# Routing and expert stages on one core: the first expert's stage gets its own visit tables and VectorE order, the first search shorter ends, and two weight quarters wait for the gather

## The chip, the cores and the metric

One core of a Trainium2 chip runs the whole program. The metric is the device time of one execution in microseconds (us), the median of three runs. The profile is of one further execution, and its times are counted from the start of its span.

## What is computed

The program does an attention-like recurrence over 3,072 tokens of 320 values, then sends every token to one of eight experts with room for 384 tokens each, and passes the result through a gated product:

```python
order = np.argsort(-(x @ w_gate).flatten())      # all (token, expert) pairs, best first
for idx in order:
    tok, e = idx // E, idx % E
    if assigned[tok] >= 0 or counts[e] >= cap:    # cap = 3072 // 8 = 384
        continue
    assigned[tok] = e; counts[e] += 1
for e in range(E):                                # E = 8
    h = np.maximum(x[assigned == e] @ w1[e], 0)   # 320 -> 1024
    out[assigned == e] = h @ w2[e]                # 1024 -> 320
return ((out @ w_a) * (out @ w_b)) @ w_out        # 320 -> 1536 -> 320
```

## The kernel before

**The first part** (until about 166 us) is the recurrence; it leaves the rows `xs` in HBM and the gate values `logit`, 24 tiles of 128 tokens by 8 experts, in SBUF. The change doesn't touch it.

**Which expert fills first.** The kernel finds one expert at a time. Each token proposes its best expert (`highest`, `weigh_rest`, `propose_rest`; one-hot in `ohc`), the score becomes a key (`keys`), and a search of `ROUNDS` = 11 rounds finds the key from which on an expert is full. One round of the first search is: VectorE compares all keys with 15 candidates (`compare`, tile `cmp`), TensorE counts (`count_tiles`), VectorE tests (`is_full`), TensorE spreads the answer (`spread`), VectorE picks the digit (`narrow`). Beside it VectorE splits one part of the gated product's weights a round (`low_second`, `low_rest`). Then `give` marks the chosen tokens, `filled` names the expert (`name_expert`, semaphore `expert_known`, on which SyncE starts the expert's weights) and makes `memberb`; TensorE sums it (`ranks`), VectorE turns it into slots (`places`, four `one_hot`), TensorE adds these up (`slots`), and `rows` writes the token numbers `idx_g`, with which GpSimd gathers three tiles of 128 rows into `xg`.

**An expert's stage** (`turn`) is, on TensorE: `up(k,f)` for f = 0 to 7 (8 matmuls of 384 columns each, in `psA`, `psB`), `down(k,f)` for f = 0 to 4 (8 matmuls each), `down_ends` (the downs 5 to 7 sorted by output), `pair_first` and `pair(k,g)` for g = 0 to 11 (16 matmuls, a and b of the gated product), and `project(k,g)` (9 matmuls of 320 columns) behind `pair(k,g+1)`. `up(k+1,0)` and `up(k+1,1)` stand ahead of the last `project`. Every fp32 operand is split into a high and a low part: ScalarE writes the high part, VectorE subtracts for the low one. For the weights these are `high_parts(k,q)` and `low_parts(k,q)`, q = 0 to 3 for the quarters, of which q = 0 holds f = 0 and 1, q = 1 holds 2 and 3 and so on; for `w_out` `high_out(q)` and `low_out(q)`; for the gathered rows `columns` and `low` (`x1_hi`, `x1_lo`); for the hidden values ScalarE's Relu and `h_low`; in the gated product ScalarE's copy `a_sb` and cast `ab_hi`, VectorE's `multiply(g)` and `rest_of(g)`. `project(k,g)` waits for `rest_of(g)`, `pair(k,g+1)` for `multiply(g-1)`.

**The next search runs inside the stage.** For k = 0 to 5 the search for expert k+1 is spread over stage k. On TensorE it consists of short visits: tables (`up_at`, `down_at`, `ends_at`, `pair_at`, `project_at`) say before which matmul of which block a visit stands: `c(r)` counts for round r, `b(r)` adds up what `tally(r)` made of it, then `total`, `ranks`, `slots`. On VectorE `tally(r)` and `narrow(r)` stand in a written order between `h_low`, `multiply` and `rest_of`. Engines work strictly in order, so a visit whose input isn't there holds everything behind it.

**The first stage** (k = 0) has more to do than the others: quarters 2 and 3 of its weights are split in it (`SPLIT_EARLY`), and so is `w_out` in four quarters, whose raw data lie in the buffers `xg` and `o_sb`. SyncE issues, in this order: the four quarters of the first expert (`weights(0)`: four DMAs each, two raw buffers in turn), the four of `w_out`, then `weights(1)` and so on. GpSimd starts the gather for expert 1 when all of `w_out` is split.

**Ahead of the first stage** VectorE does `low_parts(0,0)`, `low_parts(0,1)`, `low_rest(1,1)`, `leave_full`, `leave_out`, and then `low` of the three gathered tiles mixed with the next proposal. Of each tile, ScalarE first widens it (`widen` copies 64 columns, so that the third block of 128 is whole), then TensorE transposes three blocks (`turn_tile`), ScalarE takes the high part (`columns`), VectorE the low part (`low`). `up(0,0)` waits for all three low parts.

## Time and profile before

| | |
|---|---|
| median of 3 runs | 847.12 us (846.85 to 848.1) |
| the profiled execution | 850.41 us, of which its span is 848.7 us |
| TensorE matmul, busy | 772.6 us (91% of the span), 5728 instructions |
| TensorE weight load | 727.8 us (86%) |
| VectorE | 633.7 us (75%), 1839 instructions |
| ScalarE | 288.6 us (34%) |
| GpSimd | 150.4 us (18%) |
| mean granted clock of TensorE | 0.963 of full speed |

In the page's slices each digit is the busy share of a fortieth of the span (21.2 us) in tenths, and 9 is 90% or more. The granted clock is given in tenths of 2.4 GHz, so 5 is 1.2 GHz. TensorE's busy times overlap, since a matmul begins before the one before it has ended.

### The profile page before, as it was taken

Reading aid. Unit: us, or ns where it says so; the run is one execution under the profiler, and the core shown is the slowest. Engines: PE = TensorE matmul, PEld = TensorE weight load, DVE = VectorE, ACT = ScalarE, POOL = GpSimd, SP = SyncE. Lnnn points to the kernel's source line nnn. Section 1 sums busy time; section 2 is a strip of 40 time slices with the busy share of each in tenths; the row PEclk is TensorE's granted clock in tenths of the full one; section 3 lists DMA queues with packets and bytes.
Section 4 is the critical chain, followed back from the end, with each engine's and each line's share of the span. In section 5 each row is a group of like instructions: output and inputs, shape, how many; then the busy total and the mean of one; then the engine's idle time right before and its main releaser. Section 6 shows DMA issues by size and latency. Waiting matters only on the chain.

```text
span 848.7 us, 16472 instructions
## 1 busy us (share of the span) xinstructions
PE 772.6 (91%) x5728; PEld 727.8 (86%) x5728; DVE 633.7 (75%) x1839; ACT 288.6 (34%) x522; POOL 150.4 (18%) x201
## 2 busy tenths in 40 slices
PE   0999999742699999999999999999999999999996
PEld 0999999631699989998998899999989999999995
DVE  7699999888878887797788778877877883364321
ACT  4334344321333432252234224322522352243322
POOL 6565556301000110011011001100110010011001
PEclk9999999855799999999999999999999999999998
DMA  3777668403301400230032005002300230130000
GB/s 110 232 225 206 201 213 239 142 0 99 107 24 46 138 24 2 70 92 23 0 94 81 8 0 159 24 0 66 93 24 0 69 98 30 55 92 24 1 1 24
DMA packets 51696, 66.63 MB, mean 79 GB/s; under 512 B 6448, under 2 KB 42304, under 8 KB 51648
## 3 DMA queue, kind: packets, MB, share of 16 engines
q1 hardware_dynamic: 37424, 50.31, 19.8%
q10 hardware_dynamic: 11856, 7.87, 3.1%
q0 software_dynamic: 2368, 7.88, 2.9%
q8 instruction: 22, 0.36, 0.2%
q14 instruction: 26, 0.21, 0.1%
HBM read 57.88 MB, written 8.16 MB: 78 GB/s over the span
## 4 chain that ended last, share of the span: by engine, by line
PE 52%; DVE 17%; DMA 4%; issue 3%; ACT 2%; SPq 1%; POOL 1%; DVEq 0%; POOLq 0%; ACTq 0%
PE acc L901 19%; PE psB L901 16%; PE psA L901 15%; DMA w_raw<-in_w_dram 4%; DVE w_lo L1398 2%; DVE ab L1479 2%; DVE w_lo L1394 1%; DVE cmp L1223 1%; DVE ab_lo L1485 1%; DVE at_slot L1374 1%; DVE w_hi L1396 1%; PE psT L1008 1%; ACT a_sb L1197 1%; DVE x_lo L1424 1%; PE psT L1022 1%
## 5 line engine op out<-in xcount | busy, mean ns | idle before, releaser
L901 PE MATMUL psA<-x_hi,wa 128*128 128x384 f32 x480 | 133.9, 341 | 0.0
L901 PE MATMUL psB<-x_hi,wb 128*128 128x384 f32 x480 | 131.3, 337 | 0.0
L1479 DVE TENSOR_TENSOR ab<-a_sb,psB 128x384 f32<-128x384 f32 x96 | 53.0, 552 | 71.1 <-ACT a_sb L1197 64.3
L1197 ACT COPY a_sb<-psA 128x384 f32<-128x384 f32 x96 | 46.1, 480 | 172.1 <-PE psB L901 172.1
L869 POOL DMA_INDIRECT xg<-xs_dram,idx_g x24 | 26.3, 1097 | 438.5 <-DVE idx_g L1388 433.6
L901 PE MATMUL psB<-x_lo,wb 128*128 128x384 f32 x288 | 98.7, 343 | 0.0
L901 PE MATMUL psA<-x_lo,wa 128*128 128x384 f32 x288 | 97.3, 338 | 0.0
L901 PEld LDWEIGHTS psB<-x_hi,wb 128*128 128x128 f32 x480 | 87.4, 188 | 0.0
L901 PE MATMUL acc<-wo_hi,ab_hi 128*128 128x320 f32 x276 | 87.3, 316 | 0.0
L901 PE MATMUL acc<-wo_lo,ab_hi 128*128 128x320 f32 x276 | 86.7, 314 | 0.0
L901 PE MATMUL acc<-wo_hi,ab_lo 128*128 128x320 f32 x276 | 85.6, 310 | 0.0
L901 PEld LDWEIGHTS psA<-x_hi,wa 128*128 128x128 f32 x480 | 85.4, 188 | 0.0
L1190 ACT CAST ab_hi<-ab 128x384 fp32r<-128x384 f32 x94 | 48.3, 513 | 77.3 <-DVE ab L1479 77.3
L1485 DVE TENSOR_TENSOR ab_lo<-ab,ab_hi 128x384 fp32r<-128x384 f32 x94 | 52.2, 555 | 15.1 <-ACT ab_hi L1190 13.9
L881 POOL DMA_INDIRECT out_dram<-o_sb,idx_s x24 | 25.6, 1069 | 188.9 <-ACT o_sb L1144 184.0
L901 PEld LDWEIGHTS psB<-x_lo,wb 128*128 128x128 f32 x288 | 54.2, 188 | 0.0
L901 PEld LDWEIGHTS psA<-x_lo,wa 128*128 128x128 f32 x288 | 54.1, 188 | 0.0
L901 PEld LDWEIGHTS acc<-wo_lo,ab_hi 128*128 128x128 f32 x276 | 52.0, 188 | 0.0
L901 PEld LDWEIGHTS acc<-wo_hi,ab_lo 128*128 128x128 f32 x276 | 51.9, 188 | 0.0
L901 PEld LDWEIGHTS acc<-wo_hi,ab_hi 128*128 128x128 f32 x276 | 51.9, 188 | 0.0
L1223 DVE SCALAR_TENSOR_TENSOR cmp<-key,round_at,steps_of 128x384 bf16<-128x384 f32 x78 | 48.3, 619 | 2.8
L478 PE MATMUL psO<-toks,prob 128*128 128x96 f32 x384 | 49.0, 282 | 0.4 <-DVE prob L598 0.4
(277 smaller groups left out, 1771.8 us busy)
## 6 DMA issues: line engine op xcount, KB each, us to landing
w_raw<-in_w_dram SPq DMA_DIRECT2D x32, 320.0 KB, 3.8
w_raw<-in_w_dram SPq DMA_DIRECT2D x32, 256.0 KB, 3.1
toks<-in_tok_dram SPq DMA_DIRECT2D x24, 324.0 KB, 3.4
qks<-in_qk_dram SPq DMA_DIRECT2D x48, 160.0 KB
w_raw<-in_w_dram SPq DMA_DIRECT2D x64, 64.0 KB, 3.2
gate<-in_tok_dram SPq DMA_DIRECT2D x6, 640.0 KB, 4.9
xs_dram<-y ACTq DMA_DIRECT2D x24, 160.0 KB, 3.5
qst<-in_qk_dram ACTq DMA_DIRECT2D x48, 60.0 KB
```

What stands on the lines that cost most here:

```text
L478: last = pe.matmul(psO[:, h * DA:h * DA + NP_], prob[n][:, h, :], toks[b][:, H * D + h * DA:H * D + h * DA + NP_], start=True, stop=True)
L869: pool.indirect_dma_start(out=xg[:, t, 0:DM], out_offset=None, in_=xrows, in_offset=bass.IndirectOffsetOnAxis(ap=idx_g[:, t:t + 1], axis=0 ...
L881: pool.indirect_dma_start(out=out, out_offset=bass.IndirectOffsetOnAxis(ap=idx_s[:, t:t + 1], axis=0), in_=o_sb[:, t, :], in_offset=None). ...
L901: last = pe.matmul(ps, w, x, start=start, stop=stop)
L1008: last = pe.matmul(psG, cmp[:, js, :].rearrange("p j i -> p (j i)"), ohc[:, js, :].rearrange("p j e -> p (j e)"), start=(n == 0), stop=(n ...
L1022: pe.matmul(psM, ones[:, :], part_at[:, :, :].rearrange("p i e -> p (i e)"), start=True, stop=True).then_inc(sm["counted"], 1)
L1190: act.copy(to[:, :], ab[g % 2][:, :]).then_inc(sm["ab_hi_ready"], 1)
L1197: act.copy(a_sb[g % 2][:, :], psA[g % 2][:, 0:CAP]).then_inc(sm["a_copied"], 1)
L1223: dve.scalar_tensor_tensor(out=cmp[:, :, :], in0=key[lv][:, :].unsqueeze(2).broadcast_to([P, TILES, 16]), scalar=round_at[:, r, 15:], in1= ...
L1398: dve.tensor_tensor(w2_lo[q][:, :, :], w2_raw[n][:, :, 0:2 * P], f32(w2_hi[q][:, :, 0:2 * P]), ALU.subtract).then_inc(sm["w_lo_done"], 1)
L1479: dve.tensor_tensor(ab[g % 2][:, :], a_sb[g % 2][:, :], psB[g % 2][:, 0:CAP], ALU.mult).then_inc(sm["ab_done"], 1)
L1485: dve.tensor_tensor(of[1][of[2]][:, :], ab[g % 2][:, :], f32(of[0][of[2]][:, :]), ALU.subtract).then_inc(sm["ab_ready"], 1)
```

## The change

Six things are edited. (1) The first search's proposal is shorter (`propose_first`): no clamp, the one-hot written straight into `ohc`, and only the high half of the key ahead of the first comparison; `low_half` stands behind it. (2) Ends of a search: `give` and `filled` write bf16 results straight from the reduction; `give` of the first search multiplies `ohc`; `filled` of the first search drops `newly`, and that of the others names the expert behind `memberb`. (3) Quarters 2 and 3 of the first expert's weights are issued when the second gathered tile has landed. (4) Of the first three tiles, the first two blocks are transposed without waiting for `widen`, and `up(0,0)` becomes `first_up`, whose five matmuls with `x1_hi` come ahead of the three with `x1_lo`. (5) `low_parts(0,1)` goes behind the search's `keys`, `low_rest(1,1)` into the stage. (6) In the first stage all visits stand elsewhere, VectorE has an order of its own, the `w_out` quarters and weight quarters are split at other points, two `turn_tile` go behind their `project`, and the gather for expert 1 waits for three quarters of `w_out`, not four.

```diff
-SPLIT_EARLY = {1: 2, 2: 3}
-WO_EARLY = 4
+SPLIT_EARLY = {0: 2, 3: 3}
+WO_EARLY = {6: 0, 7: 1}
...
                 at_least(sp, sm["w_split"], k * Q + q - 1)
+                if isinstance(k, int) and k == 0 and q == 2:
+                    sp.wait_ge(gathered[T - 2], 16)
...
         gather(0)
-        pool.wait_ge(sm["wo_split"], Q)
+        pool.wait_ge(sm["wo_split"], Q - 1)
...
+            else:
+                pe.wait_ge(gathered[t], 16 * (k + 1))
             for j in range(3):
+                if j == 2 and ps is not psT:
+                    pe.wait_ge(sm["xg_wide"], T * k + t + 1)
...
-        pe.wait_ge(sm["x1_ready"], T)
-        up(0, 0)
-        up(0, 1)
+        def first_up():
+            c, ps = slice(0, P), psA[0][:, 0:CAP]
+            pe.wait_ge(sm["w_split"], 1)
+            pe.wait_ge(sm["x1_hi_ready"], T)
+            for j in range(2):
+                pe.matmul(ps, w1_hi[0][:, j, c], x1_hi[:, j, :], start=(j == 0), stop=False)
+                pe.matmul(ps, w1_lo[0][:, j, c], x1_hi[:, j, :], start=False, stop=False)
+            pe.matmul(ps, w1_hi[0][:, 2, c], x1_hi[:, 2, :], start=False, stop=False)
+            pe.wait_ge(sm["x1_ready"], T)
+            for j in range(3):
+                last = pe.matmul(ps, w1_hi[0][:, j, c], x1_lo[:, j, :], start=False, stop=(j == 2))
+            last.then_inc(sm["up_done"], 1)
+        first_up()
+        up(0, 1, {6: lambda: count(1, 0)})
...
+            if early:
+                up_at = {2: {6: b(0)}, 4: {2: c(1)}, 6: {0: c(2)}, 7: {5: c(3)}}
+                down_at = {1: {2: b(1)}, 3: {2: b(2)}, 4: {4: b(3)}}
+                ends_at = {10: c(4), 17: b(4)}
+                pair_at = {0: {6: c(5)}, 1: {0: b(5)}, 2: {8: c(7)}, 3: {8: c(8)}, 4: {8: c(9), 15: b(9)}, 5: {6: b(10)},
+                           6: {10: lambda: ranks(p)}, 7: {11: lambda: slots(p, 0)},
+                           8: {1: lambda: slots(p, 2), 9: lambda: slots(p, 3)}}
+                project_at = {0: {0: c(6), 8: b(6)}, 1: {0: b(7)}, 2: {0: b(8)}, 3: {8: c(10)}, 4: {8: lambda: total(p)},
+                              6: {4: lambda: slots(p, 1)}}
...
-                    if beside and 8 <= g < 8 + T:
+                    if beside and 8 <= g < 8 + T and not (early and g < 7 + T):
                         turn_tile(k + 1, g - 8)
...
                 project(k, g, project_at.get(g, {}))
+                if early and 8 <= g < 7 + T:
+                    turn_tile(k + 1, g - 8)
...
-                if early and g < Q - 1:
-                    high_out(g + 1)
+                if early and g in (2, 4):
+                    high_out(g // 2 + 1)
...
+        def propose_first():
+            highest(logit)
+            step(dve.tensor_tensor(weight[:, :, :], first[:, :, :], tb(tie8[:, :]), ALU.mult))
+            step(dve.tensor_reduce(wmax[:, :], weight[:, :, :], AX.X, ALU.max))
+            step(dve.tensor_tensor(ohc[:, :, :], weight[:, :, :], eb(wmax[:, :]), ALU.is_equal))
+            high_half()
+            step(dve.tensor_copy(key[0][:, :], halfi[:, 0, :]))
+            compare(0)
...
-            step(dve.tensor_reduce(newtie[:, :], given[:, :, :].rearrange("p j e -> p e j"), AX.X, ALU.add))
-            dve.tensor_copy(mine[:, :], newtie[:, :]).then_inc(sm["given_ready"], 1)
+                dve.tensor_reduce(mine[:, :], given[:, :, :].rearrange("p j e -> p e j"), AX.X, ALU.add
+                                  ).then_inc(sm["given_ready"], 1)
...
-            step(dve.tensor_tensor(newly[:, :], now_full[:, :], was_full[:, :], ALU.subtract))
-            name_expert(p, newly[:, :])
-            step(dve.tensor_tensor(lm[:, :, :], given[:, :, :], tb(newly[:, :]), ALU.mult))
-            step(dve.tensor_reduce(member[:, :], lm[:, :, :], AX.X, ALU.max))
-            dve.tensor_copy(memberb[:, :], member[:, :]).then_inc(sm["member_ready"], 1)
+            at_first = isinstance(p, int) and p == 0
+            if not at_first:
+                step(dve.tensor_tensor(newly[:, :], now_full[:, :], was_full[:, :], ALU.subtract))
+            new = (now_full if at_first else newly)[:, :]
+            if at_first:
+                name_expert(p, new)
+            step(dve.tensor_tensor(lm[:, :, :], given[:, :, :], tb(new), ALU.mult))
+            dve.tensor_reduce(memberb[:, :], lm[:, :, :], AX.X, ALU.max).then_inc(sm["member_ready"], 1)
+            if not at_first:
+                name_expert(p, new)
...
+            if early:
+                tally(p, 0)
+                low_parts(0, 2)
+                narrow(p, 0)
+                h_low(k, 1)
+                tally(p, 1)
+                h_low(k, 2)
+                low_parts(0, 3)
+                narrow(p, 1)
...
+                for g in range(4):
+                    tally(p, 5 + g)
+                    if g != 1:
+                        low_out((g + 1) // 2)
+                    multiply(g)
+                    narrow(p, 5 + g)
+                    rest_of(g)
+                tally(p, 9)
+                narrow(p, 9)
+                multiply(4)
+                tally(p, 10)
+                rest_of(4)
+                narrow(p, 10)
+                give()
+                multiply(5)
+                filled(p)
+                rest_of(5)
+                places(p)
+                multiply(6)
+                one_hot(p, 0)
+                rest_of(6)
+                one_hot(p, 1)
+                one_hot(p, 2)
+                multiply(7)
+                one_hot(p, 3)
+                rest_of(7)
...
             rows(p)
+            if early:
+                multiply(8)
+                low_out(3)
+                rest_of(8)
             low_parts(k + 1, 0)
-            multiply(8)
+            if not early:
+                multiply(8)
             low_parts(k + 1, 1)
```

## Rows read from the trace of the kernel before

**Rows 1.** The page: VectorE's busy time, and TensorE's granted clock by slices

```profile
PE 772.6 (91%) x5728; PEld 727.8 (86%) x5728; DVE 633.7 (75%) x1839; ACT 288.6 (34%) x522; POOL 150.4 (18%) x201
PEclk9999999855799999999999999999999999999998
```

**Rows 2.** Windows: the first stage and the second (TensorE, weight load, VectorE, ScalarE, GpSimd, clock, DMA)

```profile
222.00:301.00 79.00, 74.20 (x486) 68.59 (x484) 65.56 (x205) 31.05 (x58) 3.24 (x3) 1.00 0.19 56
301.00:380.50 79.50, 79.17 (x516) 74.07 (x517) 64.09 (x209) 26.67 (x54) 6.54 (x6) 1.00 0.16 50
```

**Rows 3.** Timeline of VectorE, start of the first search (start, duration, what)

```profile
167.65 0.18 DVE L1244 TENSOR_SCALAR wmax<-wmax 128x24 f32<-128x24 f32 x1
...
168.25 0.26 DVE L1247 CAST ohc<-prop 128x192 bf16<-128x192 f32 x1
...
170.06 0.62 DVE L1223 SCALAR_TENSOR_TENSOR cmp<-key,round_at,steps_of 128x384 bf16<-128x384 f32 x1
```

**Rows 4.** Timeline of VectorE, end of the first search

```profile
196.13 0.26 DVE L1306 COPY given<-prop 128x192 f32<-128x192 f32 x1
...
197.35 0.17 DVE L1311 CAST mine<-newtie 128x8 bf16<-128x8 f32 x1
...
199.44 0.18 DVE L1328 CAST memberb<-member 128x24 bf16<-128x24 f32 x1
```

**Rows 5.** Timeline of GpSimd: the first and the third gather of stage 0

```profile
207.16 1.26 POOL L869 DMA_INDIRECT xg<-xs_dram,idx_g  x1 [43.75 <-DVE idx_g L1388]
...
210.01 1.14 POOL L869 DMA_INDIRECT xg<-xs_dram,idx_g  x1 [0.30 <-issue]
```

**Rows 6.** Timeline of ScalarE: weight quarter 0 of experts 0 and 1, gathered tiles 1 and 3

```profile
204.98 0.83 ACT L1124 CAST w_hi<-w_raw 128x768 fp32r<-128x768 f32 x1 [30.96 <-DMA w_raw<-in_w_dram]
...
210.40 0.24 ACT L1148 COPY xg<-xg 128x64 f32<-128x64 f32 x1 [1.24 <-DMA xg<-xs_dram,idx_g]
...
214.57 0.24 ACT L1148 COPY xg<-xg 128x64 f32<-128x64 f32 x1 [1.12 <-DMA xg<-xs_dram,idx_g]
...
278.91 0.83 ACT L1124 CAST w_hi<-w_raw 128x768 fp32r<-128x768 f32 x1
```

**Rows 7.** Timeline of TensorE: first stage, its start, its waits and the next stage's start

```profile
214.87 0.90 PE L893 MATMUL acc<-identf,xg 128*128 128x128 f32 x3 [0.84 <-ACT xg L1148]
216.93 0.69 PE L901 MATMUL psA<-x_hi,w_hi 128*128 128x384 f32 x1 [1.16 <-DVE x_lo L1424]
...
222.07 0.34 PE L901 MATMUL psA<-x_hi,w_hi 128*128 128x384 f32 x1
...
227.15 0.23 PE L1022 MATMUL psT<-part_at,ones 128*128 128x120 bf16 x1 [2.65 <-DVE part_at L1272]
...
231.53 0.23 PE L1022 MATMUL psT<-part_at,ones 128*128 128x120 bf16 x1 [0.79 <-DVE part_at L1272]
...
278.05 0.30 PE L1043 MATMUL psT<-where,at_slot 128*128 128x6 bf16 x6 [0.74 <-DVE at_slot L1374]
...
300.93 0.44 PE L901 MATMUL psA<-x_hi,w_hi 128*128 128x384 f32 x1 [0.48 <-DVE x_lo L1424]
```

**Rows 8.** Timeline of VectorE: expert named, and the last third of stage 0

```profile
271.17 0.15 DVE L1317 TENSOR_SCALAR expert_at<-wtie 128x1 int32<-128x1 f32 x1
...
284.10 0.69 DVE L1394 TENSOR_TENSOR w_lo<-w_raw,w_hi 128x512 fp32r<-128x512 f32 x1
...
286.37 0.55 DVE L1479 TENSOR_TENSOR ab<-a_sb,psB 128x384 f32<-128x384 f32 x1
...
292.67 0.56 DVE L1485 TENSOR_TENSOR ab_lo<-ab,ab_hi 128x384 fp32r<-128x384 f32 x1
```

**Rows 9.** Timeline of SyncE's queue: first DMA of expert 0's and of expert 1's weights

```profile
199.80 0.40 SPq L847 DMA_DIRECT2D w_raw<-in_w_dram  x1
...
272.24 0.39 SPq L847 DMA_DIRECT2D w_raw<-in_w_dram  x1
```

**Rows 10.** Groups by form, 222 to 301 us: low parts of `w_out` in `xg` (busy, mean ns)

```profile
L1406 DVE TENSOR_TENSOR wo_lo<-xg,wo_hi 128x960 fp32r<-128x960 f32 x2 | 2.3, 1152 | 0.0
```

More of the change, by code:

```diff
@@ L1081, in turn @@
                 pair_at = {6: {0: lambda: ranks(p)}}
-            if beside:
+            if beside and not early:
                 pair_at |= {7: {2: lambda: slots(p, 0), 11: lambda: slots(p, 1)}, 8: {4: lambda: slots(p, 3)}}
@@ L1257, in keys, with low_half @@
             step(dve.tensor_scalar(halfi[:, 0, :], bits[:, :], 16, None, ALU.logical_shift_right))
+        def propose_first():
[6 more added lines that the diff above has]
+            compare(0)
+        def low_half():
+            step(dve.tensor_scalar(halfi[:, 1, :], bits[:, :], 65535, None, ALU.bitwise_and))
+            step(dve.tensor_copy(half[:, 1, :], halfi[:, 1, :]))
+            step(dve.tensor_scalar(lo1[:, :], half[:, 1, :], UNIT, UNIT, ALU.mult, ALU.add))
+        def keys():
+            high_half()
             step(dve.tensor_scalar(halfi[:, 1, :], bits[:, :], 65535, None, ALU.bitwise_and))
@@ L1425, in low @@
                               ALU.subtract).then_inc(sm["x1_ready"], 1)
-        highest(logit)
-        weigh_rest(True)
-        propose_rest(True)
-        keys()
+        propose_first()
+        low_half()
         start = ct.n
@@ L1446, in _ @@
         low_parts(0, 0)
-        low_parts(0, 1)
-        low_rest(1, 1)
         leave_full()
         leave_out()
+        propose()
         low(0, 0, acc[0])
-        propose()
-        for t in range(1, T):
-            low(0, t, acc[t])
         weigh_rest()
+        low(0, 1, acc[1])
         propose_rest()
+        low(0, 2, acc[2])
         keys()
-        per = ct.n - start + 3 * ROUNDS
+        per = ct.n - start + 3 * ROUNDS + 2
         start = ct.n - per
@@ L1495, in low_x2 @@
                                   ).then_inc(sm["x2_ready"], 1)
-            if beside == "search":
-                if early:
-                    low_parts(0, 2)
+            if early:
[7 more added lines that the diff above has]
+                narrow(p, 1)
+                h_low(k, 3)
+                tally(p, 2)
+                low_rest(1, 1)
+                h_low(k, 4)
+                narrow(p, 2)
+                h_low(k, 5)
+                h_low(k, 6)
+                tally(p, 3)
+                h_low(k, 7)
+                narrow(p, 3)
+                tally(p, 4)
+                fold_x2()
+                low_x2(0, 0)
+                narrow(p, 4)
+                low_x2(1, 2)
+                low_x2(2, 1)
+                for g in range(4):
[24 more added lines that the diff above has]
+                rest_of(7)
+            elif beside == "search":
                 for r in range(AHEAD):
@@ L1505, in turn @@
                         h_low(k, 6)
-                    if early and r == 0:
-                        low_parts(0, 3)
-                    if early and r == 2:
-                        low_out(0)
                 tally(p, 5)
@@ L1520, in turn @@
                     rest_of(g)
-                    if early and g:
-                        low_out(g)
                 tally(p, 9)
@@ L1532, in turn @@
                 filled(p)
-                if early:
-                    low_out(3)
             else:
```

64 lines of the change are left out of this document (32 added, 32 removed).

## The prediction

> **What bounds the kernel now.** I read the page first: VectorE is busy for 75% of the span, TensorE at half clock in only two or three slices of 40 [rows 1]. The windows then show two kinds of time. From 301 us on a stage is TensorE's: 79.2 of 79.5 us busy. The first stage is not: from 222 to 301 us TensorE is busy for 74.2 of 79 us and VectorE for 65.6 [rows 2]. The rest is the stretch before 217 us, where TensorE has nearly nothing to do and works at 1.2 GHz, and where the chain is VectorE (search), GpSimd, DMA, ScalarE, TensorE, one behind the other [rows 3 to 6]. So a cut counts in full before 217 us, and inside stage 0 where TensorE waits: 2.65 and 0.79 us for `part_at`, 0.74 for `at_slot`, 0.48 for `x1_lo` at the stage's end [rows 7]. Everything behind 301 us has the same work before and after, so I take the shift of the next stage's first matmul (300.93 us before) as the whole effect.
>
> **Start of the search.** The clamp (0.18 us and a gap of 0.03) and the cast (0.26 and 0.03) go: 0.5 us. From 168.25 to 170.06 us the cast and seven instructions on 24 values pass, so each of these takes (1.81 - 0.29) / 7 = 0.22 us [rows 3]. Three of them leave the path ahead of the first comparison, but `low_half` puts three behind it, in round 0, where VectorE also splits a weight part before it tests. I take them as coming back in full (0.66 us); if TensorE's count hid them, that would be a gain more. The one-hot is now made by one `is_equal` that writes bf16; I take it as long as the one it replaces. Its nearest rows are the cast's 0.26 and the comparison's 0.62 [rows 3], bounds 0.1 below and 0.3 above what I take. Sum -0.5 (-1.2 to -0.2).
>
> **Ends of the search.** A copy (0.26), two casts (0.17, 0.18) and `newly` (on 8 values like the first cast, so 0.17) go, each with its 0.03 [rows 4]: -0.9. Reductions that write bf16 may take 0.1 more or less each. So the index is there, and the gather begins, at 207.16 - 1.4 = 205.8 us [rows 5]; the weights, named 1.2 us earlier, are issued at 198.6 and land at 203.8 (5.2 us from issue [rows 9, 6]), in time for `low_parts(0,0)` behind the index.
>
> **The gather.** The first tile lands 210.40 - (207.16 + 1.26) = 2.0 us after its issue ends, the third 214.57 - (210.01 + 1.14) = 3.4 us after [rows 5, 6]. Between them the 0.72 MB quarters 2 and 3 were issued. If these now wait for the second tile, the third should land in 2.0 too: -1.4 (bounds 0 and -1.4). It lands at 211.7 us. Queued behind SyncE's new wait are quarters 2 and 3 and all of `w_out`. Quarter 2 is issued at about 210.5 and lands by 216 (5.2 us from issue), and ScalarE asks for it behind the first Relu, at about 216.5. I cost the wait at nothing; if the quarter is late, ScalarE is held, then `low_parts(0,2)`, then `up(0,4)` at about 223.
>
> While GpSimd issued the gathers, VectorE used to do `low_parts`; now it is in `leave_full` and `leave_out`, with a copy and three `tensor_scalar` on 8 and 24 values. Instructions of this size take 0.17 to 0.18 us [rows 3, 4]; even if each held GpSimd for its whole length, that were 0.7 us. The Trainium skill (SBUF — State Buffer, Who interferes with whom) says that a copy or a `tensor_scalar` of VectorE can take the port pair that it shares with GpSimd, which then waits until the instruction ends, and that `tensor_tensor` has no such mode. The rule speaks against this change; by it the third tile would land up to 0.7 us later, and the time would be 843.3. The rows of before show no such meeting; I leave it out of the sum and keep the 0.7 for the range.
>
> **From the third tile to `up(0,0)`.** Before, widening stood ahead of the transposes (214.57 to 214.87), and the first matmul came at 216.93, behind `x1_lo`. Two transposes now cover the widening (-0.3), and five matmuls on `x1_hi` cover VectorE's low part, which takes about 0.6 (-0.6) [rows 6, 7]. Sum to here -0.5 - 0.9 - 1.4 - 0.9 = -3.7: `first_up` at 213.25 us.
>
> **To `up(0,2)`.** Before, the 16 matmuls took 222.07 - 216.93 = 5.14 us, 0.32 each, at 1.2 GHz; then the clock was up [rows 7]. I keep the same distance to the rise, and add 0.25 for the count that now stands in `up(0,1)` and no longer in `up(0,2)`: 218.65. VectorE must have `low_parts(0,1)` by then. Its order gives index 205.3, `low_parts(0,0)` 207.5 (2.1 to 2.3 each [rows 8]), `leave_full`, `leave_out`, proposal and the three `low` until 214.4, `keys` until 216.4, `low_parts(0,1)` until 218.5. Level, with 0.1 to spare. Shift here -3.4.
>
> **Ups and downs.** `low_parts(0,2)` and `(0,3)` were each done ahead of a `tally` for which TensorE waited at 227.15 and 231.53: 2.65 + 0.79, and 0.2 each to refill the matmul pipeline: -3.8 [rows 7]. The new order has the tally first and the weights behind. Walking both orders together I find two visits that come 0.2 us early (`b(0)`, `b(3)`): +0.4. One count has left the stretch: -0.25. At `down_ends` the shift is -3.4 - 3.8 + 0.4 - 0.25 = -7.0.
>
> **The pairs.** Here VectorE gets fuller: the search runs one pair later. Waits that go: `at_slot` (0.74 and the refill, 1.0 [rows 7]) and a small one, together -1.2. Waits that come, in the clock of before:
> - `total` stands at the end of `project(0,4)` instead of inside `pair(0,5)`, 1.6 us later, and the name comes behind `memberb`, 0.8 later. Expert 1's weights are issued at 272.24 + 2.4 = 274.6 and land at 279.8. ScalarE's two casts behind g = 6, begun at 278.91 before and 1.5 us long, hold it until 281.4 and with it `a_sb(7)`, `multiply(7)` and the last `one_hot`; the visit `slots(3)` waits: +1.0 [rows 6, 8, 9].
> - Behind `rows`, VectorE did 9.1 us of work from 284.10 until `rest_of(9)` ended at 293.2 [rows 8], having worked ahead of `multiply(8)`. Now `multiply(8)` comes first, and VectorE idles for `a_sb(8)`; then come the same 9.1 us and `low_out(3)` (1.15, 1.07 to the next start [rows 10]): 10.2. TensorE has between the end of `pair(0,8)` and `project(0,9)` two pairs (2.8 each), two projects (1.3 each) and a turn (0.3): 8.5. With 0.8 for the copy, `project(0,9)` waits 0.8 + 10.2 - 8.5 = +2.5.
> - From `rest_of(9)` to `up(1,0)` VectorE has 6.7 us of its own, in place of the 7.7 that lay between 293.2 and 300.93 [rows 7, 8], so about 0.4 more than the 0.48 waited before is left at the end: +0.4.
>
> Sum: -7.0 - 1.2 + 1.0 + 2.5 + 0.4 = -4.3; with the first search's hidden part half believed, **-4.5 us**. The profiled execution would give 850.41 - 4.5 = 845.9; the median of before lies 3.3 us lower, so I predict 847.1 - 4.5 = **842.6 us**.
>
> **Later stages.** In five of them the name comes behind `memberb` (+0.8, less 0.2 for the cast). In stage 0 the weights landed 5.2 us after 272.24, at 277.4, and the cast began at 278.91 [rows 6, 9]; a like cover of 1.5 in the others hides the 0.6. I cost it at nothing. The dropped casts lie where TensorE is the bound: nothing.
>
> **The rivals.**
> - *VectorE catches up* (0.2): the two waits at the end of stage 0 (2.5 and 1.0) don't arise, since the weights land sooner or ScalarE takes them between. For it: VectorE idled for 13.4 of 79 us before [rows 2]. Against it: the 10.2 us against 8.5. Time: 842.6 - 3.5 = 839.1, with the hidden `low_half` 838.6.
> - *VectorE as the bound of the whole stage* (0.1): the split and `low_rest` moved into it (3.1 us) and it idles as much as before, since its waits are on the same ScalarE copies. From about 216.4 it has 70.6 us of work (the 65.6 of rows 2 and what moved in) and 13.4 idle: 300.4, which is 0.5 before 300.93. Time 846.6, no change.
> - *Later names cost in each search stage* (0.07): held ScalarE, 0.4 for each of five: 844.6.
> - *Shared port or a slow third tile* (0.08): +0.7 to +1.4: 843.3 to 844.
> - *Slower than before* (0.04): the clock doesn't come up with `first_up`, because of the gap behind the transposes or the wait for `low_parts(0,1)` ahead of `up(0,2)`. The place is TensorE behind 218.6; the price is 0.16 us a matmul (half of the 0.32). With a gain of 4.5, it decides from 28 matmuls on, and is slower by over 0.2% from (4.5 + 1.7) / 0.16 = 39 on, five more ups and downs; ten of these would give 842.6 + 80 x 0.16 = 855.4. Against it: TensorE kept its clock through the wait of 2.65 us at 227 [rows 1, 7].
>
> The forecast itself has 0.5, the remaining 0.01 is an edit that does nothing. Its own range is 841 to 844.5 (search start -0.7 to +0.3, reductions 0.2 either way, 1 us for each of the two new waits). The range for 8 in 10 goes from the first rival's 838.6 to 845.4. A difference under 0.2% (1.7 us) can't be told from none: faster 0.5 + 0.2 + 0.07 + 0.08 and a little of the second rival, 0.86; same 0.09; slower 0.05.
>
> **What would show it.** `idx_g` about 1.4 us earlier; ScalarE's widening of tile 3 about 2.0 us behind the end of its issue; the first `up` at 213 and `up(0,2)` at 218.7 with no wait between; no wait over 0.5 us for `part_at`; then waits for `ab_lo` of about 2.5 us at `project(0,9)` and of 1 us for `at_slot`; the second stage's first matmul at 296.4. Wrong it would be if TensorE waits at other visits, if a quarter is late for ScalarE behind the first Relu, or if VectorE is level at the end.

## The result, and the profile after

| | before | changed |
|---|---|---|
| median | 847.51 us (846.85 to 848.1, 4 runs) | 841.36 us (840.43 to 842.24, 4 runs) |
| profiled execution | 850.41 us, span 848.7 | 840.43 us, span 838.6 |
| ratio | | 0.9929, 95% interval 0.9915 to 0.9943 |

The four runs of before are the three of the table further up and one more. The change made the kernel faster by 0.7%: the medians are 6.2 us apart (4.5 were forecast). Two repeats beside other experiments gave 0.9948 (0.9934 to 0.9961; 843.39 us) and 0.9953 (0.9940 to 0.9967; 842.97 us), 4.5 and 4.0 us between the medians.

The page of the changed kernel, the lines that answer to [rows 1]:

```profile
PE 768.6 (92%) x5728; PEld 724.9 (86%) x5728; DVE 621.1 (74%) x1820; ACT 288.8 (34%) x522; POOL 151.0 (18%) x201
PEclk9999999855999999999999999999999999999998
```

Windows of the first stage and the second; the columns are those of [rows 2]. The first of them begins 1.6 us ahead of `up(0,2)`, while that of [rows 2] begins with it:

```profile
213.00:292.00 79.00, 75.54 (x491) 69.62 (x490) 68.61 (x209) 30.80 (x58) 3.64 (x3) 1.00 0.26 78
292.00:371.00 79.00, 78.66 (x515) 73.59 (x514) 63.42 (x206) 26.64 (x54) 6.51 (x6) 1.00 0.17 50
```

From the start of `up(0,2)` to the next stage's first matmul VectorE now has 66.8 us of work in 77.1 us (65.6 in 78.9 before), and still TensorE idles less, 2.9 us in place of 4.8.

**How to compare the two profiles.** Their spans differ by 10.1 us, more than the medians. The first part, which the change doesn't touch, ended 3.87 us later in the first profile of before (166.09 against 162.22 us); in a second profile of the unchanged kernel it ended at 162.97, and in all others at 162.1 to 163.6. Nor does the part behind the second stage's first matmul differ by more than its scatter: 547.8 and 547.2 us in two profiles of before, 547.0 to 548.3 in three of the changed kernel. So I count from the first instruction of the first search to the first matmuls of the second and third stages:

| us from the search's start | before, 2 profiles | changed, 3 profiles | forecast shift | measured |
|---|---|---|---|---|
| `idx_g` written | 40.6, 40.6 | 39.3, 39.2, 39.3 | -1.4 | -1.4 |
| third tile there | 48.5, 48.9 | 45.4, 45.5, 45.5 | -2.8 | -3.0 |
| first `up` | 50.8, 51.3 | 47.0, 47.1, 47.0 | -3.7 | -3.8 |
| `up(0,2)` | 56.0, 56.0 | 52.4, 52.7, 52.4 | -3.4 | -3.6 |
| first pair | 81.1, 81.7 | 73.6, 73.8, 73.6 | -7.0 (at `down_ends`) | -7.5 |
| second stage's first matmul | 134.8, 135.8 | 129.4, 131.5, 130.8 | -4.3 | -5.4, -3.3, -4.1 |
| third stage's first matmul | 213.0, 213.9 | 207.5, 210.1, 208.9 | -4.3 | -5.4, -2.9, -4.1 |

The measured column is against the first profile of before; `down_ends` moved by 7.41. In the second profile of before TensorE's granted clock fell once inside the first stage, and so it did in the second and third of the changed kernel, but not in the two first profiles. Like compared with like, the second stage's first matmul moved by 5.4 us where the clock stayed up, and by 4.3 and 5.0 us where it fell.

**The start.** Timeline of VectorE in the changed kernel, the start of the search that answers to [rows 3]:

```profile
163.78 0.36 DVE L1293 TENSOR_TENSOR ohc<-first,wmax 128x192 bf16<-128x192 f32 x1
...
165.03 0.62 DVE L1256 SCALAR_TENSOR_TENSOR cmp<-key,round_at,steps_of 128x384 bf16<-128x384 f32 x1
```

The bf16 one-hot takes 0.36. The first comparison begins 2.81 us behind the search's start, before 3.97 (170.06 - 166.09); at the search's end 0.44 of these 1.16 us are left.

VectorE, the ends, that answer to [rows 4], and then the index and three small instructions of `leave_full`:

```profile
192.22 0.49 DVE L1358 TENSOR_REDUCE mine<-given 128x8 bf16<-128x192 f32 x1
...
194.04 0.35 DVE L1379 TENSOR_REDUCE memberb<-lm 128x24 bf16<-128x192 f32 x1
...
201.49 0.16 DVE L1440 SCALAR_TENSOR_TENSOR idx_g<-found 128x3 uint32<-128x3 f32 x1
...
203.73 0.16 DVE L1385 COPY was_full<-now_full 128x8 f32<-128x8 f32 x1
203.93 0.17 DVE L1386 TENSOR_SCALAR room<-now_full 128x8 f32<-128x8 f32 x1
204.13 0.33 DVE L1387 TENSOR_SCALAR pen<-now_full 128x8 f32<-128x8 f32 x1
```

GpSimd's gathers of stage 0 and then the first two of expert 1, that answer to [rows 5]:

```profile
201.93 1.26 POOL L871 DMA_INDIRECT xg<-xs_dram,idx_g  x1 [41.84 <-DVE idx_g L1440]
203.49 0.99 POOL L871 DMA_INDIRECT xg<-xs_dram,idx_g  x1 [0.30 <-issue]
204.78 0.95 POOL L871 DMA_INDIRECT xg<-xs_dram,idx_g  x1 [0.30 <-issue]
...
274.14 0.95 POOL L871 DMA_INDIRECT xg<-xs_dram,idx_g  x1 [68.41 <-DVE idx_g L1440]
275.39 1.75 POOL L871 DMA_INDIRECT xg<-xs_dram,idx_g  x1 [0.30 <-issue]
```

ScalarE: the third tile, quarter 3 of expert 0's weights, and expert 1's quarter 0, that answer to [rows 6]:

```profile
207.66 0.25 ACT L1181 COPY xg<-xg 128x64 f32<-128x64 f32 x1 [0.67 <-DMA xg<-xs_dram,idx_g]
...
219.87 0.83 ACT L1157 CAST w_hi<-w_raw 128x768 fp32r<-128x768 f32 x1 [1.50 <-DMA w_raw<-in_w_dram]
...
269.03 0.83 ACT L1157 CAST w_hi<-w_raw 128x768 fp32r<-128x768 f32 x1 [2.47 <-DMA w_raw<-in_w_dram]
```

The third tile is there 207.66 - (204.78 + 0.95) = 1.93 us behind the end of its issue, 3.42 before. The 1.50 is new: quarter 3 lay behind a release that now comes later. SyncE's queue, the first DMAs of quarter 3 and of expert 1's weights, that answers to [rows 9]:

```profile
214.70 0.37 SPq L849 DMA_DIRECT2D w_raw<-in_w_dram  x1
...
263.77 0.39 SPq L849 DMA_DIRECT2D w_raw<-in_w_dram  x1
```

TensorE, start and all waits over 0.3 us of the first stage, that answers to [rows 7]:

```profile
207.68 0.90 PE L901 MATMUL acc<-identf,xg 128*128 128x128 f32 x3 [0.39 <-DMA xg<-xs_dram,idx_g]
209.24 0.66 PE L1072 MATMUL psA<-x_hi,w_hi 128*128 128x384 f32 x1 [0.66 <-ACT x_hi L1149]
...
214.59 0.45 PE L909 MATMUL psA<-x_hi,w_hi 128*128 128x384 f32 x1 [0.52 <-DVE w_hi L1453]
...
272.49 0.30 PE L1051 MATMUL psT<-where,at_slot 128*128 128x6 bf16 x6 [0.31 <-DVE at_slot L1426]
...
284.82 0.42 PE L909 MATMUL acc<-wo_hi,ab_hi 128*128 128x320 f32 x1 [2.16 <-DVE ab_lo L1533]
...
291.64 0.44 PE L909 MATMUL psA<-x_hi,w_hi 128*128 128x384 f32 x1 [0.45 <-DVE x_lo L1476]
```

The 2.65 and 0.79 for `part_at` are gone. In their place stands one wait of 2.16 at `project(0,9)`, where the walk of the two orders had put 2.5.

### The profile page after: what moved, and what is told of

It reads as the page before. It is cut to its first block, busy times and chain, and to the rows that moved or that the text cites. A ratio compares the mean times of both kernels' runs of the same rounds, so it can differ in the third digit from the quotient of the medians.

```text
span 838.6 us, 16454 instructions
## 1 busy us (share of the span) xinstructions
PE 768.6 (92%) x5728; PEld 724.9 (86%) x5728; DVE 621.1 (74%) x1820; ACT 288.8 (34%) x522; POOL 151.0 (18%) x201
## 4 chain that ended last, share of the span: by engine, by line
PE 55%; DVE 15%; DMA 4%; issue 2%; ACT 2%; SPq 1%; POOL 0%; DVEq 0%; ACTq 0%; POOLq 0%
PE acc L909 20%; PE psB L909 16%; PE psA L909 16%; DMA w_raw<-in_w_dram 3%; DVE w_lo L1450 2%; DVE ab L1527 1%; DVE w_lo L1446 1%; DVE cmp L1256 1%; DVE ab_lo L1533 1%; DVE at_slot L1426 1%; DVE w_hi L1448 1%; PE psT L1016 1%; ACT a_sb L1230 1%; DVE x_lo L1476 1%; PE psT L1030 1%
## 5 line engine op out<-in xcount | busy, mean ns | idle before, releaser
L1223 ACT CAST ab_hi<-ab 128x384 fp32r<-128x384 f32 x94 | 48.2, 513 | 74.7 <-DVE ab L1527 73.6
L478 PE MATMUL psO<-toks,prob 128*128 128x96 f32 x384 | 46.9, 275 | 0.0
```

The source lines that it names most:

```text
L478: last = pe.matmul(psO[:, h * DA:h * DA + NP_], prob[n][:, h, :], toks[b][:, H * D + h * DA:H * D + h * DA + NP_], start=True, stop=True)
L1223: act.copy(to[:, :], ab[g % 2][:, :]).then_inc(sm["ab_hi_ready"], 1)
```

## The experiments

Each ratio is to before, measured on the same chip, with its 95% interval. A gain in us is the difference of the medians.

**The unchanged kernel once more, and the changed kernel twice (b0_before, e0_after, e9_after).** No edit.

> The kernel before, profiled once more. Theory (a wait of TensorE of 2 us or more drops its clock to 1.2 GHz for 3.4 us in some executions and not in others, whatever the kernel): behind the wait of 2.65 us for part_at the clock may be down this time, and the stretch from the search's start to the second stage is then 1.5 us longer than 134.8; if it stays up it is 134.8 within 0.3. The start of the search was at 166.1 us in the first profile of this kernel and between 162.2 and 163.6 in five profiles of kernels with the same first part; I expect it in that lower range now. Rival (something in this program holds the first part back): 166 again.

> The changed kernel again, unedited, beside the others of this group. The ratio should be 0.992 to 0.994. Theory (the part ahead of the routing search varies from execution to execution by some us, whatever the kernel): in this profile the start of the first search lies anywhere between 162 and 166.5 us, and from it to the second stage's first matmul it is 129.4 us again, within 0.2. Rival (the change shortens the first part too): the start of the search lies at 162.2 again.

> The changed kernel again, for comparison on the same chip with the three others. Ratio 0.993 to 0.995. The wait of about 2.2 us at project(0,9) is there; the clock behind it is down for 3.4 us or not; where it is down, the stretch from the first pair to the second stage is 57.2 to 57.7 us, where not, 55.9.

Measured: b0_before, one run, 847.75 us; e0_after 0.9948, e9_after 0.9953. Both repeats have the 2.15 and 2.16 us at `project(0,9)`, but behind it something that the first profile lacks. The first profile of the changed kernel, windows behind that wait (us, then PE, weight load, VectorE, ScalarE and GpSimd busy with their counts, granted clock, DMA share, GB/s):

```profile
286.00:288.00 2.00, 2.00 (x15) 1.99 (x13) 1.83 (x5) 1.34 (x4) 0.00 (x0) 1.00 0.07 27
288.00:290.00 2.00, 2.00 (x14) 1.97 (x14) 1.94 (x5) 1.47 (x4) 0.00 (x0) 1.00 0.00 0
```

The same windows in e9_after, whose wait ended at 285.94:

```profile
284.00:286.00 2.00, 0.06 (x1) 0.06 (x1) 1.90 (x6) 1.61 (x4) 0.00 (x0) 1.00 0.96 297
286.00:288.00 2.00, 2.00 (x9) 2.00 (x10) 1.61 (x5) 1.32 (x4) 0.00 (x0) 0.63 0.56 166
288.00:290.00 2.00, 2.00 (x9) 1.96 (x8) 1.84 (x5) 1.52 (x4) 0.00 (x0) 0.51 0.00 0
290.00:292.00 2.00, 2.00 (x13) 2.00 (x12) 1.90 (x4) 0.90 (x2) 0.00 (x0) 1.00 0.00 0
```

TensorE is full in both; the granted clock is 1.00 in one and 0.51 to 0.63 in the other from about 286.6 to 289.9 us, that is 1.2 instead of 2.4 GHz, and a 2 us window holds 9 matmuls and not 14 or 15. From the first pair to the next stage it took 55.85 us in the first profile, 57.65 and 57.19 in the repeats. `slots(3)` waited 0.31, 1.03 and 0.56; less that, the clock cost 57.65 - 55.85 - 0.72 = 1.1 and 57.19 - 55.85 - 0.25 = 1.1 us. Some of its price is hidden, since the 0.45 us wait at the handover is gone there.

The mean granted clock is known for every execution, profiled or not, though not where in it the clock was down. Of the first comparison's four executions of the changed kernel three had 0.966 or more, of the repeats' eleven only one. Over all fifteen, those at 0.966 or more took 840.43 to 842.24 us, those at 0.965 took 841.88 to 843.75, and those at 0.964 or less 842.79 to 845.03. So the 6.2 against 4.5 and 4.0 us goes with the clock.

**Does the third tile land sooner because the quarters wait? (e1_no_gather_wait).** SyncE's new wait is left out.

```diff
-                if isinstance(k, int) and k == 0 and q == 2:
-                    sp.wait_ge(gathered[T - 2], 16)
```

> The changed kernel without SyncE's wait for the second gathered tile. Theory (quarter 2 competes with the gathers, so the third tile lands 3.4 us after its issue ends in place of 1.9): up to 1.4 us of the first matmul are given back, and since VectorE has 0.7 us of slack ahead of the third low part, the second stage's first matmul comes 0.7 to 1.4 us later, ratio 0.001 to 0.0015 above the changed kernel's. Rival (only quarter 3 was what slowed the third tile, and quarter 3 now waits for a raw buffer anyway until 214.7 us): the third tile lands in 2.0 to 2.3 us and the time is the changed kernel's within 0.3 us.

Measured: 844.14 us, 0.9957 (0.9945 to 0.9970), 0.75 above e0_after. ScalarE's line for the third tile in e1_no_gather_wait:

```profile
209.96 0.24 ACT L1179 COPY xg<-xg 128x64 f32<-128x64 f32 x1 [1.56 <-DMA xg<-xs_dram,idx_g]
```

It is there 3.92 us behind the end of its issue instead of 1.93 to 2.02, and the first `up` comes 49.02 us behind the search's start instead of 47.0. So the wait on SyncE does shorten the landing by 1.9 us. Of these, 0.95 (against e0_after) to 1.7 (e9_after) are left at the next stage's first matmul. The time bears this out only weakly: the two intervals overlap.

**The old stage behind the new start (e2_old_stage).** Visits, VectorE's order and split points of stage 0 as before, but `low_parts(0,1)` and `low_rest(1,1)` stay where the change put them.

```diff
-SPLIT_EARLY = {0: 2, 3: 3}
-WO_EARLY = {6: 0, 7: 1}
+SPLIT_EARLY = {1: 2, 2: 3}
+WO_EARLY = {4: 0}
...
-        up(0, 1, {6: lambda: count(1, 0)})
+        up(0, 1)
...
-            early = isinstance(k, int) and k == 0
+            early = False
```

> The changed kernel with the old visit tables, the old VectorE and ScalarE order of stage 0 and the old gather wait; the new start up to the first up stays, the last part of the second product's weights is split inside the stage. Theory (the new order removes 3.8 us of waits in the ups and downs and gives 2 back at the stage's end): 1.5 to 2.2 us slower than the changed kernel, with the waits of 2.6 and 0.8 us for part_at back and none of 2 us for ab_lo. Rival A (the stage's order is most of the gain): 4 us or more slower than the changed kernel, level with before within 1.5 us. Rival B (the stage's end takes all of it back): within 0.5 us of the changed kernel.

Measured: 847.38 us, 0.9993 (0.9984 to 1.0003), 4.0 above e0_after: nothing of the gain is left, as rival A had it. `up(0,2)` comes as early as in the changed kernel (52.40), but the first pair at 81.21 us, where before had it (81.07). TensorE in e2_old_stage:

```profile
219.60 0.23 PE L1030 MATMUL psT<-part_at,ones 128*128 128x120 bf16 x1 [2.03 <-DVE part_at L1321]
...
233.53 0.23 PE L1030 MATMUL psT<-part_at,ones 128*128 128x120 bf16 x1 [1.89 <-DVE part_at L1321]
```

Two waits instead of 2.65 and 0.79, the second two visits later than before, since `low_rest`, `low_out` and a late quarter 3 now stand ahead of that `tally`. The clock fell behind both. So the test is confounded: two more pieces of VectorE's work stand in the stage than before, and the old order has no room for them. It shows that the early start is lost if this work is moved into the old order, not what the start or the stage's tables alone are worth. e6 and e7 were made for that.

**The old ends (e3_old_ends).** In the later searches the copies and casts come back, and the name ahead of `memberb`.

```diff
-            if at_first:
-                name_expert(p, new)
+            name_expert(p, new)
...
-            if not at_first:
-                name_expert(p, new)
```

> The changed kernel with the old ends of every search but the first: casts back in give and filled, the expert named ahead of the member mask. Theory 1 (the 0.8 us that the stages from the second on became shorter comes from the later searches' shorter ends): the stretch from the second stage's first matmul to the end of the span is 547.8 us as before, not 547.0, and the time 0.8 us longer. Theory 2 (it is the start of each stage, which falls as it may against the transfers): the stretch stays at 547.0 within 0.3. Inside stage 0 the weights of expert 1 are named 0.6 us sooner, so ScalarE is held 0.6 less; up to 0.3 us sooner there.

Measured: 842.64 us, 0.9942 (0.9930 to 0.9954), against 0.9948 for e0_after on the same chip. In its profile the five later search stages come to 393.9 us together, in the repeats of the changed kernel to 392.0 and 392.5; but the two profiles of before, whose later searches end in the same old way, have 392.1 and 391.9, and the first of the changed kernel 391.3. From the second stage to the end profiles with the same later stages differ by more than e3's excess (546.3 us in e2_old_stage, 548.3 in e9_after; 549.2 here), and the medians don't bear it out. A cost of the later names or a gain from the dropped casts is not to be seen; one of some 1 us either way isn't excluded.

**Start and stage apart (e6_start_alone, e7_stage_with_old_start).** e6 is e2 with `low_parts(0,1)` and `low_rest(1,1)` back ahead of the tiles:

```diff
         low_parts(0, 0)
+        low_parts(0, 1)
+        low_rest(1, 1)
         leave_full()
...
-        low_parts(0, 1)
         h_low(0, 0)
```

e7 keeps the new stage and takes away edits 3 and 4:

```diff
-                if isinstance(k, int) and k == 0 and q == 2:
-                    sp.wait_ge(gathered[T - 2], 16)
...
-        first_up()
+        pe.wait_ge(sm["x1_ready"], T)
+        up(0, 0)
```

> The kernel before with the shorter search, the shorter ends, the wait for the gather and the high parts first, but VectorE's old order ahead of the stage (low_parts(0,1) and low_rest(1,1) before leave_full) and the old stage. Theory (the start's gain needs VectorE to have less to do between the index and the third low part): the first up comes at 48.6 to 49.2 us from the search's start (50.8 before, 47.0 changed), since VectorE needs 9.5 us behind the index whatever the third tile does; the waits of 2.65 and 0.8 for part_at stay; 1.5 to 2.3 us faster than before. Rival (the start's parts gain 3.7 by themselves): first up at 47.0, 3.5 us faster than before.

> The changed kernel without SyncE's wait, with widening ahead of the transposes and a whole up(0,0) behind all three low parts, as before; search, ends, VectorE's order and stage 0 are the changed ones. Theory (the terms of the start add up, and the new stage doesn't need them): the first up at 49.8 to 50.3 us from the search's start (47.0 changed, 50.8 to 51.3 before), the second stage's first matmul 1.5 to 2.8 us later than in the changed kernel, the time 2 to 3 us above it. Rival (VectorE is the bound ahead of the stage, so that TensorE's earlier start bought little): under 1 us above it.

Measured: e6_start_alone 845.46 us, 0.9963 (0.9949 to 0.9977); e7_stage_with_old_start 844.99 us, 0.9982 (0.9973 to 0.9991), 2.0 us above e9_after on the same chip. TensorE in e6_start_alone:

```profile
209.24 0.66 PE L1072 MATMUL psA<-x_hi,w_hi 128*128 128x384 f32 x1 [0.66 <-ACT x_hi L1149]
...
213.09 1.33 PE L1077 MATMUL psA<-x_lo,w_hi 128*128 128x384 f32 x3 [1.90 <-DVE x_lo L1476]
```

The waits of 2.65 and 0.80 us for `part_at` are back, as forecast. The first `up` begins as early as in the changed kernel (47.1 us behind the search's start, where 48.6 to 49.2 was expected), but it stops behind its five matmuls on `x1_hi` for 1.90 us, because VectorE, busy with two more splits, has not made `x1_lo`; `up(0,2)` comes at 54.51 (52.4 with the change). So it takes edit 5, `low_parts(0,1)` behind `keys` and `low_rest(1,1)` in the stage, to make the early tile worth its whole 3.6 us at `up(0,2)`. But even with VectorE's whole order as before, the start alone is worth 2.9 us. In e7_stage_with_old_start the tile lands 3.87 us behind its issue and the first `up` stands at 50.15; behind its wait at `project(0,9)` the clock fell as in the repeats, and its next stage begins 2.3 us behind that of e9_after. The gains, 2.9 and 1.9 us, don't have to add up: each part leaves VectorE late at another place.

**What does the wait at `project(0,9)` hang on? (e4_low_out, e5_tail).** e4 moves only `low_out(3)` from behind `rows` to where VectorE idled:

```diff
                 one_hot(p, 2)
+                low_out(3)
                 multiply(7)
...
                 multiply(8)
-                low_out(3)
                 rest_of(8)
```

e5 does that and spreads what stands behind `rows`, a piece of the next proposal or one quarter between two results of ScalarE:

```diff
-                multiply(8)
-                low_out(3)
-                rest_of(8)
-            low_parts(k + 1, 0)
-            low_parts(k + 1, 1)
+                low_parts(k + 1, 0)
+                multiply(8)
                 leave_full()
+                rest_of(8)
+                low_parts(k + 1, 1)
+                multiply(9)
                 leave_out()
+                rest_of(9)
                 propose()
...
                 multiply(11)
                 low(k + 1, 2)
                 rest_of(11)
+                low_parts(k + 1, 2)
```

> The changed kernel with the fourth low part of w_out ahead of multiply(7), where VectorE sat idle for 1.5 us, in place of behind multiply(8). Theory (the wait at project(0,9) is VectorE's work between multiply(8) and rest_of(9), and that becomes 1.07 us less): the wait shrinks from 2.15 to 1.1 us; it then is too short to drop the clock, which took 1.6 us more in three of four profiles; together 1 to 2.5 us faster than the changed kernel. Rival (that wait is hidden further on, since VectorE's order until the third low part of the next rows sets the stage's end): under 0.5 us.

> As e4, and the last third of stage 0 in another VectorE order: low_parts(1,0) behind rows, where VectorE sat idle for 1.3 us waiting for a_sb(8), leave_full, leave_out and the proposal spread into the waits for ScalarE, rest_of(9) ahead of the proposal, and low_parts(1,2) behind the third low part of the rows. Theory: no wait over 0.6 us at project(0,9) and none over 1 us at the next up; the stretch from the first pair to the next stage is 53.5 to 54.5 us in place of 55.9 (57.7 with the clock down), and the time 2 to 4 us below the changed kernel's. Rival A (the transfers of expert 1's third quarter, and ScalarE behind them, set the end): under 1 us. Rival B (VectorE's work only moves, and the first count of the next search waits for it): the next stage starts sooner and its first count waits over 1.5 us longer.

Measured: e4_low_out 842.08 us, 0.9922 (0.9907 to 0.9936); e5_tail 841.18 us, 0.9911 (0.9897 to 0.9925). The changed kernel wasn't run on that chip, so their gain over it isn't known from these times: its own ratio was 0.9929 to 0.9953 in three comparisons. TensorE in e4_low_out:

```profile
285.38 0.42 PE L909 MATMUL acc<-wo_hi,ab_hi 128*128 128x320 f32 x1 [1.71 <-DVE ab_lo L1533]
```

The wait fell by 0.45 us for 1.07 us of VectorE's time taken away (1.1 us of wait were expected, 1.71 are left): less than one for one, because `rest_of(8)`, now without `low_out(3)` ahead of it, waited 0.58 us for ScalarE. The clock stayed at 1.00. In e5_tail the waits at `project(0,9)` and at the handover are gone and the stretch from the first pair is 53.1 us long (55.85 to 57.65 with the change). But VectorE's lateness moved on, into the next stage's first count:

```profile
296.26 0.26 PE L1016 MATMUL psT<-ohc,cmp 128*128 128x64 bf16 x3 [2.33 <-DVE cmp L1256]
```

**The last quarter too (e10_tail, e8_tail_keys).** e10 is e5 again; e8 also takes the last quarter out of the way of the keys that this count needs:

```diff
-            low_parts(k + 1, 3)
+            if not early:
+                low_parts(k + 1, 3)
             h_low(k + 1, 0)
...
             h_low(k + 1, 1)
+            if early:
+                low_parts(k + 1, 3)
```

> The kernel of e5 again, on the same chip as the changed kernel. Theory (its gain is the wait at project(0,9) and what it does to the clock, less the wait of 2.3 us that now stands at the next search's first count): 1.5 to 3 us below the changed kernel. Rival (chips or executions differ by as much): within 1 us of it.

> As e5, with the fourth low part of expert 1's weights behind keys and h_low(1,1) in place of ahead of h_low(1,0). Theory (the wait of 2.33 us at the next search's first count is VectorE's four instructions of low_parts(1,3), 2.1 us): that wait shrinks to 0.3; the second visit may wait up to 1.3; together 0.5 to 1.5 us below e5. Rival (VectorE owes the work and TensorE waits for it at the next visit instead): the waits at both visits together are again over 2 us and the time is e5's within 0.4.

Measured, with e9_after (842.97 us) on the same chip: e10_tail 841.50 us, 0.9940 (0.9924 to 0.9955); e8_tail_keys 840.06 us, 0.9926 (0.9913 to 0.9940), so 2.9 us under the changed kernel and 6.9 under before. TensorE in e8_tail_keys:

```profile
294.43 0.26 PE L1016 MATMUL psT<-ohc,cmp 128*128 128x64 bf16 x3 [0.23 <-DVE cmp L1256]
...
297.75 0.23 PE L1030 MATMUL psT<-part_at,ones 128*128 128x120 bf16 x1 [1.59 <-DVE part_at L1321]
```

The 2.33 us became 0.23 and, one visit later, 1.59. On this chip this is the lowest time of the three, and it is under both kernels. How firmly: its interval ends where e9_after's begins (0.9940), and those of e10_tail and e9_after overlap. One and the same kernel, e5 and e10, had 0.9911 on one chip and 0.9940 on the other, so differences of 0.3% between two comparisons say little.

**What the other orders gain.** The third stage's first matmul shows it, counted again from the search's start: 207.1 us in e4_low_out, 207.3 in e5_tail, 207.5 in e10_tail, 207.1 in e8_tail_keys. The changed kernel has 207.5 in the profile in which its clock stayed up, and 210.1 and 208.9 in the two in which it fell. So the wait taken from `project(0,9)` came back almost whole in the next stage (from its first matmul to the third stage's it took 80.5 to 80.8 us in e5, e10 and e8, against 78.1 to 78.6), and what these orders gain over the changed kernel in the profiles is, but for 0.1 to 0.5 us, the fall of the clock. In all four the clock stayed up behind their waits.

## Why the prediction came out as it did

Right in direction and place; in the size of the gain 1.7 us too low, level, and 0.5 too high in the three comparisons (4.5 against 6.2, 4.5 and 4.0 us). One step failed, the clock behind the new wait, and one was left out, quarter 3. That the repeats meet the 4.5 is in part luck: without the clock the stage moved by 5.4 us where 4.3 were forecast, since the ups and downs gave 0.5 more and the waits in the pairs cost less, and the clock that was left out took about as much away again. The 845.9 us for the profiled execution missed by 5.5, of which 3.9 are the first part.

- **Start of the search**: -0.5 forecast, -0.44 at the search's end. Of the 1.16 us ahead of the first comparison 0.72 came back by the search's end, against the 0.66 set aside for `low_half`. The 0.2 us taken off the sum for a hidden part of it had nothing to stand on.
- **Ends**: -0.9 forecast, -0.9 measured; the index 1.36 us earlier. The bf16 reductions took 0.49 and 0.35 us, which needed no correction.
- **The gather**: right, and tested. Landing 1.93 us behind the issue (2.0 forecast), 3.92 without SyncE's wait. The shared-port rival did not come to pass: the issues took 0.99 and 0.95 us while VectorE was in `leave_full` and what follows it. What took longer was VectorE's own `pen`, 0.33 us where `room`, of the same form, took 0.17.
- **First `up` and `up(0,2)`**: -3.8 and -3.6 against -3.7 and -3.4. "Level, with 0.1 to spare" was short by 0.5: TensorE waits 0.52 us for the last piece of `low_parts(0,1)`, but it had come up to 2.4 GHz earlier (3.6 us behind the first `up`, not 5.1) and lost nothing by it. In the repeats the clock rose 5.9 and 4.8 us behind the first `up`, and `up(0,2)` stood no more than 0.3 us later.
- **Quarters behind SyncE's wait**: quarter 2 was in time. Quarter 3 was the step I left out. Its buffer is free only when `low_parts(0,1)` is done, which the change puts later, so it was issued at 214.70, behind what the old kernel had (211.70), though the search's start was 3.87 earlier. ScalarE waited 1.50 us for it and VectorE 0.31; TensorE nothing. It cost nothing here, but I had costed only quarter 2.
- **Ups and downs**: -7.0 forecast at `down_ends`, -7.4 measured. The waits for `part_at` went completely; the trace has none at the two visits either for which I had added 0.4.
- **Pairs**: the wait at `project(0,9)` was 2.16 for 2.5, the one at `slots(3)` 0.31, 1.03 and 0.56 for 1.0, the handover no longer than before (0.45 for 0.48) where I had added 0.4. The mechanism of the second was right: ScalarE stood 2.47 us for expert 1's quarter 0, 269.03 - 263.77 = 5.26 us from its issue. How late that is in the stage varies with the execution, and the wait with it.
- **The clock**: the step that failed, "TensorE kept its clock through the wait of 2.65 us at 227". That was one execution, and I weighed the clock only at the first stage's start. In the second profile of before the same wait (2.64 us, ended at 224.03) had behind it:

```profile
224.00:226.00 2.00, 1.97 (x10) 1.97 (x11) 1.93 (x6) 0.49 (x1) 0.00 (x0) 0.77 0.00 0
226.00:228.00 2.00, 2.00 (x10) 1.60 (x9) 1.87 (x6) 0.00 (x0) 0.00 (x0) 0.50 0.00 0
```

So the change takes away one wait behind which the clock can fall and puts another in its place. The sum for the pairs (-1.2 + 1.0 + 2.5 + 0.4) should have carried a term of about 1.1 us with some chance beside it. This term and the longer waits at `slots(3)` (0.7 and 0.3 us more) are nearly all that lies between -5.4 in the first profile and the -3.3 and -4.1 of the repeats.

Rival by rival: VectorE did not catch up, and where other orders took the waits away its lateness went on into the next stage, so the 3.5 us of that rival were not to be had: e10_tail and e8_tail_keys were 1.5 and 2.9 us faster than the changed kernel. VectorE did not become the bound of the whole stage either. That rival's 70.6 us of work was too much: 65.6 and the 3.1 moved in are 68.7. Later names have no cost that shows (e3_old_ends). Slower by the clock at `up(0,2)` did not happen.

**Open**: with what frequency the clock falls behind a wait of 2 us, and what tells an execution in which it does from one in which it doesn't. That the first comparison's 6.2 against 4.5 and 4.0 us comes from executions in which it fell there is argued, from three profiles and from the mean clocks of fifteen executions; these means do not say where the clock was down, and when it rises at the stage's start counts in them too.

## What to carry over

Walk both engines' written orders together, wait by wait, through the whole stage: this gave each shift up to the first pair to half a microsecond. An early start keeps its worth only as far as the late engine can follow: 2.9 us with VectorE's old order, nothing when two more splits were put into the old stage. Work taken off one wait of a late engine turns up at its next (2.16 at `project(0,9)`, then 2.33 at a count, then 1.59 one visit on), so follow it to where the engine truly idles, and measure at a point behind the next stage: there these orders had gained 0.1 to 0.5 us, and the clock. Before you trust that a clock survives a wait, look at a second profile.

## What the runs showed of the hardware

- **A wait of TensorE of about 2 us can cost more than itself.** Of 13 such waits at full clock, the granted clock fell to 1.2 GHz behind eight: five of six of 2.15 to 2.18 us (e0, e1, e3, e7, e9; not in the first profile of the change), both of e2_old_stage (2.03 and 1.89), and one of three of 2.64 to 2.65 us (b0_before; not in the first profile of before nor in e6_start_alone). It did not fall behind the two of 2.33 us (e5_tail, e10_tail), nor behind the 1.71 of e4_low_out or the 1.59 of e8_tail_keys. The length of the wait alone doesn't sort them.
- **VectorE and GpSimd lengthen each other's instructions, and which of them is lengthened differs.** `pen` took 0.32 to 0.33 us in place of 0.17 beside the issue of the second gather in the profiles of the change and of all experiments that leave it there, and the gather took 0.99 as before. The other way round, the second gather for expert 1 took 1.75 us beside `low_out(3)` (a `tensor_tensor` of 1.15 us with both inputs in SBUF); with `low_out(3)` moved away, in e4_low_out, the same gather took its 0.95 again:

```profile
276.39 0.95 POOL L871 DMA_INDIRECT xg<-xs_dram,idx_g  x1 [0.30 <-issue]
```

The Trainium skill (SBUF — State Buffer, Who interferes with whom) says that whoever issues first has the shared port pair until its instruction ends and the other is blocked, and that a `tensor_tensor` with two inputs in SBUF stands in the way of GpSimd's reads. The trace agrees in part. `pen` begins at 204.13, when the gather's issue, 203.49 to 204.48, was already running, and ends with it at 204.46, while `low_out(3)` began at 275.17, ahead of the gather at 275.39. But `was_full` and `room` also ran inside that same issue, from 203.73 and 203.93, and took their usual 0.16 and 0.17 us, so the issue did not hold the ports for its whole length. The prediction had taken from that page only the half by which GpSimd is the one that waits.
- **A 0.72 MB load beside the third tile's gather doubles its landing**: 1.9 to 2.0 us alone, 3.9 beside quarter 2 (e1_no_gather_wait, e7_stage_with_old_start), 3.4 and 4.1 in the two profiles of before, where quarter 3 is on its way too.
